# Opening of a three-stage kernel: PSUM banks of the first merge, place of one square root, queue of one store, place of two bulk loads

### What does this kernel compute?

```python
def _attn_ref(q, k, v, beta):                 # q, k, v: 4 x 8 x 768 x 48, float32
    k_n = k / (norm(k, axis=-1) + 1e-06)
    for t in range(S):
        y[:, :, t] = einsum('bhd,bhde->bhe', q_t, state)
        v_old = einsum('bhde,bhd->bhe', state, k_t)
        state = state + beta_t * einsum('bhd,bhe->bhde', k_t, v_t - v_old)
def _moe_ref(x, w_in, w_out):                 # x: 3072 x 384, w_in: 384 x 2048, w_out: 2048 x 384
    h = maximum(x @ w_in, 0);  return (h * h) @ w_out
def _moe2_ref(x, w1, w2, w3, w_out):          # w1, w2, w3: 384 x 768, w_out: 768 x 384
    return maximum(maximum(x @ w1, x @ w2), x @ w3) @ w_out
def reference(...):
    x = attn_out.transpose(0, 2, 1, 3).reshape(3072, 384);  return _moe2_ref(_moe_ref(x, ...), ...)
```

### What was edited?

Five edits. (1) The merge of the first chunk writes PSUM banks 2 and 3 in place of 4 and 5, so its wait is for the second evacuation of `kk` products, and the wait for the third moves to `f_d(0)`. (2) The store of the first tile's inverse is issued from ScalarE's queue after `split_high(0)`, not from SyncE's. (3) `root(1)` stands after `split_high(1)`, ahead of `split_high(2)` and of ScalarE's wait for the store. (4) SyncE issues the rows of the third tile after `load_fz(0, [1])`. (5) SyncE issues weight piece 4 after piece 3.

```diff
--- before.py
+++ after.py
@@ -417,15 +417,12 @@
             sp.wait_ge(s.qk_done, 1)
             load_k(1, True)
             load_v(1)
-            sp.dma_start(rows_of[2][:], kn[2]).then_inc(s.rows_in2, 16)
             sp.wait_ge(s.ob_zero, 3)
             load_ob(0)
-            sp.wait_ge(s.kk_done, 4)
-            load_piece(4)
             sp.wait_ge(s.fz_zero, 1)
-            store_f(0)
             load_f1(0)
             load_fz(0, [1])
+            sp.dma_start(rows_of[2][:], kn[2]).then_inc(s.rows_in2, 16)
             for c in (2, 3):
                 sp.wait_ge(s.cg_ready, c + 1)
                 store_blocks(c, BLOCKS, s.b_stored)
@@ -442,6 +439,8 @@
             sp.wait_ge(s.b_stored, B_TILE)
             sp.wait_ge(s.o_stored, O_TILE)
             load_piece(3)
+            sp.wait_ge(s.kk_done, 4)
+            load_piece(4)
             sp.wait_ge(s.qk_done, 2)
             load_k(4, False)
             load_v(2)
@@ -621,10 +620,10 @@
                 pe.wait_ge(s.f1_in, 32 * (c + 1))
                 if c == 0:
                     pe.wait_ge(s.ob_zero, 3)
-                    pe.wait_ge(s.cg_ready, 3)
+                    pe.wait_ge(s.cg_ready, 2)
                 elif c > 1 and c % 2 == 0:
                     pe.wait_ge(s.s_ready, 2 * c)
-                elif c > 1:
+                else:
                     pe.wait_ge(s.xt_ready, 2 * c)
                 for p in range(PAIRS):
                     for h in range(2):
@@ -646,9 +645,11 @@
             def f_d(c):
                 pe.wait_ge(s.g_ready, 2 * (c + 1))
                 pe.wait_ge(s.d_ready, c + 1)
-                if c == 1:
+                if c == 0:
+                    pe.wait_ge(s.cg_ready, 3)
+                elif c == 1:
                     pe.wait_ge(s.s_ready, 2)
-                elif c > 1 and c % 2 == 0:
+                elif c % 2 == 0:
                     pe.wait_ge(s.xt_ready, 2 * (c + 2))
                 for p in range(PAIRS):
                     for h in range(2):
@@ -709,8 +710,8 @@
             for c in range(4):
                 kk(c, 2 * c)
             qk(0, 0)
-            x_block(0, 4)
-            g_block(0, 5)
+            x_block(0, 2)
+            g_block(0, 3)
             f_d(0)
             x_block(1, 2)
             pe.wait_ge(s.sw_zero, 1)
@@ -1068,15 +1069,20 @@
             for h in range(2):
                 r = 64 * h + HALF
                 act.dma_start(dram_b[0][1, 1, h].rearrange("u j i -> j u i"), cg_of[1][r:r + HALF, :, HALF:CH]).then_inc(s.b0_stored, 16)
-            for i in range(START_HI):
+            split_high(0)
+            act.wait_ge(s.solved, 1)
+            act.dma_start(dram_n[0].rearrange("c b s p j i -> (c b s p) j i"), d.sol_b[:]).then_inc(s.ns_stored, 16)
+            act.dma_start(dram_f[0].rearrange("c b s p j i -> (c b s p) j i"), d.sol_f[:]).then_inc(s.fs_stored, 16)
+            split_high(1)
+            root(1)
+            for i in range(2, START_HI):
                 split_high(i)
             act.wait_ge(s.fs_stored, 16)
             for b in range(2):
                 r = HALF * b
                 act.dma_start(d.fz[r:r + HALF, 0, :, r:r + HALF], dram_f[0][0, b, 0].rearrange("u j i -> j u i")).then_inc(s.fz_in, 16)
-            root(1)
-            take_x(0, 4)
-            take_g(0, 5)
+            take_x(0, 2)
+            take_g(0, 3)
             take_x(1, 2)
             root(2)
             take_y(0)
```

### Where does the old version spend its time?

The page is one execution under the profiler, slowest core; times in us unless marked ns, Lnnn a source line. Parts: engine busy times, 40 slices in busy tenths (PEclk is TensorE's granted clock), DMA queues, the critical chain, the costliest instruction groups (busy, mean ns, idle before and its releaser), DMA issues.

```text
span 944.1 us, 20905 instructions
## 1 busy us (share of the span) xinstructions
PE 868.9 (92%) x9148; PEld 743.6 (79%) x9148; DVE 428.9 (45%) x641; ACT 265.8 (28%) x464; POOL 285.4 (30%) x392
## 2 busy tenths in 40 slices
PE   2326699999999999999999999999999999999998
PEld 2326588878888888888888888887898989898988
DVE  6936365574566456645544444434323232323231
ACT  2211343233223322332233233633222222122221
POOL 4147898813941394139400000721000000000000
PEclk8658899999999999999999999999999999999999
DMA  7976764165424532353223134012020202010000
GB/s 185 220 142 148 160 148 102 52 138 132 106 60 97 131 105 60 93 129 80 64 63 91 36 95 123 9 51 67 1 67 1 67 1 67 0 67 1 34 1 34
DMA packets 123435, 76.27 MB, mean 81 GB/s; under 512 B 94320, under 2 KB 107120, under 8 KB 123344
## 3 DMA queue, kind: packets, MB, share of 16 engines
q1 hardware_dynamic: 121088, 73.89, 31.7%
q10 hardware_dynamic: 2256, 1.05, 0.4%
HBM read 53.18 MB, written 20.45 MB: 78 GB/s over the span
## 4 chain that ended last, share of the span: by engine, by line
PE 89%; DMA 3%; DVE 3%; SPq 3%; issue 1%; ACT 0%; ACTq 0%; DVEq 0%
PE psum L71 25%; PE psum L73 24%; PE psum L72 24%; PE psum L667 3%; PE psum L605 2%; PE psum L591 2%; PE psum L616 2%; PE psum L655 2%; PE psum L674 2%; PE psum L631 1%; PE psum L642 1%; DMA dram_f<-sol_f 1%; SPq L372 1%; DMA kz_first<-in_kT 1%; SPq L326 1%
## 5 line engine op out<-in xcount | busy, mean ns | idle before, releaser
L967 DVE TENSOR_TENSOR sq<-relu 128x512 f32<-128x512 f32 x96 | 76.2, 793 | 151.2 <-ACT relu L1103 151.1
L73 PE MATMUL psum<-x_lo,wb 128*128 128x512 f32 x324 | 126.3, 390 | 0.0
L72 PE MATMUL psum<-x_hi,wb 128*128 128x512 f32 x324 | 126.3, 390 | 0.0
L71 PE MATMUL psum<-x_hi,wb 128*128 128x512 f32 x324 | 126.2, 389 | 0.0
L71 PE MATMUL psum<-x_hi,win 128*128 128x512 f32 x288 | 116.3, 404 | 9.0 <-DVE x_lo L956 7.9
L1103 ACT ACTIVATE relu<-psum 128x512 f32<-128x512 f32 x96 | 57.3, 597 | 228.6 <-PE psum L73 228.6
L104 POOL TENSOR_TENSOR sol_tmp<-sol_b,sol_f 128x31 f32<-128x31 f32 (+15 forms) x155 | 90.1, 581 | 84.6 <-DMA sol_b<-dram_b 72.7
L71 PE MATMUL psum<-sq_hi,wout 128*128 128x512 f32 x288 | 114.2, 396 | 1.0 <-DVE sq_lo L972 1.0
L72 PE MATMUL psum<-x_hi,win 128*128 128x512 f32 x288 | 113.2, 393 | 0.0
L73 PE MATMUL psum<-x_lo,win 128*128 128x512 f32 x288 | 113.1, 393 | 0.0
L73 PE MATMUL psum<-sq_lo,wout 128*128 128x512 f32 x288 | 112.4, 390 | 0.0
(11 more groups left out here) (99 smaller groups left out, 1280.0 us busy)
## 6 DMA issues: line engine op xcount, KB each, us to landing
kz<-in_kT SPq DMA_DIRECT2D x40, 192.0 KB, 3.5
v_t<-in_vn SPq DMA_DIRECT2D x12, 384.0 KB, 3.5
qa<-in_qT SPq DMA_DIRECT2D x24, 192.0 KB, 3.8
nz<-in_kn SPq DMA_DIRECT2D x24, 192.0 KB, 4.3
x2T<-x SPq DMA_DIRECT2D x6, 768.0 KB, 4.1
x_raw<-x2T SPq DMA_DIRECT2D x6, 768.0 KB, 4.6
out_dram<-o_t SPq DMA_DIRECT2D x24, 192.0 KB, 1.9
raw_wb<-in_w SPq DMA_DIRECT2D x18, 192.0 KB, 4.4
```

What stands on the lines that cost most here:

```text
L71: nc.tensor.matmul(out, lhs_hi, rhs_hi, start=first, stop=False)
L72: nc.tensor.matmul(out, lhs_lo, rhs_hi, start=False, stop=False)
L73: return nc.tensor.matmul(out, lhs_hi, rhs_lo, start=False, stop=last)
L967: nc.vector.tensor_tensor(d.sq[:], d.relu[:], d.relu[:], ALU.mult).then_inc(s.sq_ready, 1)
```

### How fast was the old version?

| | before |
|---|---|
| median of 3 runs, us | 948.68 |
| the three runs, us | 947.76, 948.68, 949.23 |
| span of the profiled execution, us (its own time is not given apart from the three) | 944.1 |
| PE busy, us | 868.9 (92%) |
| DVE / ACT / POOL busy, us | 428.9 / 265.8 / 285.4 |
| mean granted TensorE clock, share of full | 0.969 |

### Did it help?

The kernel now needs 0.88% less time.

| | before | after |
|---|---|---|
| median, us (executions) | 948.95 (4) | 941.32 (4) |
| lowest to highest, us | 947.76 to 952.44 | 940.74 to 941.82 |
| ratio after/before, 95% interval | | 0.9912 [0.9891, 0.9934] |
| span of the execution with the trace, us | 944.1 | 940.0 (its own time: 941.82) |

The changed kernel is faster by 7.6 us by the medians, but the two traces differ by 4.1 us only. An execution is about 1.8 to 2 us longer than its span (941.82 against 940.0 here), so the trace of before belongs to an execution of some 946 us; 27 more executions of that kernel, timed beside the experiments in two groups, took 946.2 to 954.5 us, with medians of 948.8 (19) and 948.4 (8). The trace of before thus lies near the lower end. So the traces place 4.1 of the 7.6 us, and the medians of the experiments have to size the rest.

A forecast was written before the change was run, and what follows sets the result against it. TensorE was taken as the limit outside the opening, where it idles until the first merge. Of two savings there, 8.9 us (merge) and 8.5 (block stores), the smaller counted: 948.7 - 8.5 = 940.2 us, range 937.2 to 944.3.

The forecast's parts named there:

- where the gain ends up: After the opening: TensorE is the limit, busy 688.58 of the last 694 us, so the saving reaches the end nearly whole.
- Right: the store: First inverse's store, opening: issued at about 44.1, 3.5 us earlier, takes 8 us, lands near 52 instead of 57.35.
- done near 51: Opening: with the root run near 47, the third evacuation is done near 51 and no longer holds the first merge.
- the 54 of the prediction: SyncE's stores of the second tile's blocks start near 54 instead of 62.5, behind the rows' issue: 8.5 us.
- not 8.9: First merge: waits for its loads alone and starts near 53.7 instead of 62.64, 8.9 us earlier.
- may give back a microsecond: Second tile's block stores: they now share with the rows' 768 KB, which may give back a microsecond.
- the sum of 8.5 us: Whole kernel: the smaller of both branches' savings, the block stores' 8.5 us, taken off 948.7 to give 940.2.
- The feared way to a slower kernel: Third tile's rows, issued 16 us later, hold in-order VectorE before the state update by some 12 us: 952 us; slower 0.03.

### Why was the prediction right, and where it failed?

**Main cause.** The opening is set by SyncE's stores of the second tile's blocks, their reload and the second merge. The stores wait for whichever comes last of two branches: the square root for the second tile, its norms and the scaling of the third `kk` product; and the store of the first inverse with its reload, which SyncE issues ahead of them. Before, the root's branch came last (62.51 us against 58.20), since ScalarE waited for the store of the inverse ahead of the root, and that store sat behind 768 KB of weights. The change shortened both branches (54.85 against 54.22), and the block stores are issued at 54.86 us instead of 62.52. With the root alone put back behind the wait the kernel took 945.2 us, 3.9 more than the changed kernel, and the block stores started at 60.56 (but took 7.8 us, not 10.7, with the rows out of their way); with the weight piece alone put back it took 943.8, 2.5 more, and they started at 56.58, held by the store of the inverse. The two prices make 6.4 of the 7.6 us by which the medians differ (941.32 against 948.95), if they add up; as they lie on two branches to one wait, that isn't sure, and both undone together weren't tried.

**Right: where the gain ends up.** The prediction let the gain of the opening reach the end nearly whole, since TensorE is the limit behind it. From the first feed-forward matmul to the end it took 839.8 us before and 839.2 after, in one trace each.

**Right: the store.** It was to be issued at 44.1 us and to land in 8 us, once the weight piece and the third tile's rows were out of its way. Its halves were issued at 44.6 and 45.0 and landed in 7.0 and 7.9. The reason was half right: it is the weight piece (piece 4) that matters. With it in its old place, they took 8.8 and 10.2. With the rows in their old place, they took 7.5 and 8.5; that is 0.5 and 0.6 us more, but the second half took 7.9, 7.0 and 5.9 us in three traces without either load and with the same queue, so the rows' share lies within the scatter. The issue from ScalarE's queue brought nothing: with the store back on SyncE's queue, and the merge back in its PSUM banks, the kernel took 941.05 us. Moving piece 4 had already emptied SyncE's queue. The Trainium skill's page "DMA: Bandwidth & Descriptors", section "Queues, rings and completion order", says that SyncE's and ScalarE's queues each have a ring on the same 16 engines; this case agrees, as the other queue brought the store no separate path past the bytes of piece 4 (10.2 us with them, 5.9 to 7.9 without, and 6.4 without them on SyncE's own queue).

**Failed: the third evacuation "done near 51".** It was done at 54.85. One microsecond is an inverse that came later in this execution (44.55 for 43.58), and it is not of the change. 2.7 us are new: the early root brings the eight small operations of the norms beside GpSimd's splitting of the weights. They took 5.4 us; 2.6 before, when GpSimd had finished its splitting, and 2.1 with GpSimd held back. The prediction priced them by their duration in the old place. In the trace this error cost little: SyncE, in program order, came to the block stores at 54.22 us, close to the 54 of the prediction, and the evacuation at 54.85 held them for 0.6 us more. With GpSimd held back until the norms were done, the kernel took 941.2 us, no less than the changed one. The first merge started at 54.82, 7.8 us earlier and not 8.9, at the same time as the evacuation ended, so the change of PSUM banks, which lets the merge go ahead of that evacuation, had nothing to win.

**Failed: the rows of the third tile "may give back a microsecond".** This is the term that was mis-sized; the sum of 8.5 us even left it out. The rows are a load of 768 KB that the change put in front of the block stores. Issued 1.1 us ahead of the block stores they stretch them, with landing, from 7.3 to 10.7 us, 3.4 us. With the rows back in their old place, it was 7.5 us, and the kernel took 940.3 us, at least as fast as with the edit. The second merge thus came 5.0 us earlier in the trace, not 8.5. The feared way to a slower kernel, rows that land too late for VectorE, didn't happen: they landed 5.2 us after their issue at 53.73, at 58.9, and VectorE took them up at 67.76 without a wait.

**Not foreseen: the clock.** By the opening's end TensorE's granted clock fell from 2.4 toward 1.2 GHz (1.00 and 0.50 of full) while it still had work. In the stretch from 88 to 92 us, busy time by engine and then the granted clock, before and after:

```profile
88.00:92.00 4.00, 3.48 (x110) 3.22 (x105) 2.13 (x2) 0.54 (x1) 3.53 (x7) 1.00 0.40 129
```

```profile
88.00:92.00 4.00, 2.73 (x52) 2.73 (x53) 1.18 (x2) 0.00 (x0) 3.53 (x7) 0.59 0.93 205
```

The 64 matmuls of the second output product ran at 94.33 in 2.09 us before, and at 89.27 in 3.37 us after, 1.3 us given back:

```profile
94.33 2.09 PE L667 MATMUL psum<-qa,sw 128*64 128x64 f32 x64 [2.68 <-DVE sw L883]
```

```profile
89.27 3.37 PE L668 MATMUL psum<-qa,sw 128*64 128x64 f32 x64 [2.70 <-DVE sw L884]
```

TensorE had stood idle 2.7 us ahead of both, so this gap doesn't tell them apart; what makes the clock fall in one and not in the other isn't shown.

**The sum.** Predicted were 8.5 us, the medians differ by 7.6, within the range. The two traces alone show 3.5 us in the opening (104.30 against 100.78), and the one of before is of an execution of about 946 us, 3 us below its median. So the nearness of 7.6 to 8.5 is in part luck: the block stores started 0.8 us later than the sum had them (7.7 us earlier and not 8.5), the rows cost 3.4 us that it left out, and the clock 1.3; against that, 3.5 us of the measured gain is not in the pair of traces at all, and of the executions of the kernel before that took longer there is no trace. The scatter was narrower after (940.7 to 941.8 in four executions, against 946.2 to 954.5 in 27 before); whether the change removed what made it wide stays open.

### What carries over to other kernels?

Before an operation is moved out of a wait, look at what the other engines do at its new time: here the norms took 2.0 to 2.6 times as long beside GpSimd (5.4 us against 2.6 and 2.1), and a bulk load moved out of one store's way landed in front of twelve others. When several edits attack one wait, undo each by itself: two of five here carried most of the gain, two, undone together, were redundant, and one gained nothing. Where an instruction waits for two branches, shortening one is worth at most its distance to the other: 3.3 us of faster norms (5.4 to 2.1) were worth 0.6 us at most here. And size a gain from the medians of many executions when the kernel scatters by 1%: one pair of traces showed half of it.

### What did the runs show of the hardware?

Beside GpSimd's `tensor_tensor`, VectorE's operations on 128x32 elements with two inputs in SBUF took 0.54 to 0.92 us in place of 0.19, and the one `tensor_scalar` between them 0.91 in place of 0.18; the reciprocal, with one input, took 0.35 us in both. With the root put back behind its wait, the same operations, beside GpSimd too, took up to 1.44 us. The Trainium skill's page "SBUF — State Buffer", section "SBUF: two separate sides", says that a VectorE operation with two SBUF inputs or in a 2-port mode, and a GpSimd operation that reads SBUF, exclude each other for the whole instruction. The trace agrees for the operations with two inputs (0.54 to 0.92 us for 0.19) and for the reciprocal (0.35 in both); whether the `tensor_scalar` ran in a 2-port mode no run here shows.

A bulk transfer of 768 KB added some 3.3 us to a string of twelve 64 KB stores issued 0.5 to 1.1 us behind it in the same queue (10.7 to 10.9 us in place of 7.3 to 7.5), and 0.2 to 0.5 us where 2.5 us or more lay between (7.7 and 7.8). In the stretch from 44 to 62 us the granted clock was 0.50 both before and after, 1.2 of 2.4 GHz, whether TensorE was idle there (before) or worked 4.6 us (after). The first merge took 1.92 us in both; before, it ran at 62.64, in a stretch (54 to 70 us) that was granted 0.50 too.
